# Two-layer expert routing: 49 one-expert tiles and 11 two-block tiles per layer in place of 63 one-expert tiles

### What does this kernel compute?

```python
def _moe_ref(x, w_gate, w1, w2):            # layer 0
    logits = x @ w_gate
    expert_idx = np.argmax(logits, axis=1)
    gate_w = softmax(logits)[np.arange(N), expert_idx]
    for e in range(E):
        mask = expert_idx == e
        h = np.maximum(x[mask] @ w1[e], 0.0)
        out[mask] = gate_w[mask, None] * (h @ w2[e])

def _moe2_ref(x, w_gate, w_output_gate, w1, w2):   # layer 1: the same, and
    eom = 1 / (1 + np.exp(-(x @ w_output_gate)))
    ...
        out[mask] = gate_w[mask, None] * eom[mask, e, None] * ye

# N, D, E, F = 14336, 192, 8, 1024
```

### Which lines change?

Per layer, 49 tiles of 256 rows hold rows of one expert, full tiles only. What is left of each expert goes in 22 blocks of 128 rows, two of them to a mixed tile. In each quad of four tiles from the fifth quad of a layer to its last, the third tile is mixed. Its two blocks have experts of their own, weights in two further slots (the memory of split's and stage's second slots), and hidden runs on 128 columns per block. NT becomes 60, so the tile loop is a whole number of quads. The tables are made in more stages, each expert's padding is stored by SyncE within the first tiles, and the first load of rows waits for the scatters itself rather than for a signal of GpSimd.

```diff
-NT = N // T + E - 1
+WHOLE = N // T - (E - 1)
+MIXED = (N // P + E - 1 - J * WHOLE + 1) // 2
+NT = WHOLE + MIXED
-EARLY = 11
+EARLY = 12
+MIXQ = QUADS - MIXED
+        wslots = [wslot[:, 0, :], wslot[:, 1, :], split[:, 1, :], stage[:, 1, :].bitcast(f16)]
+        def two_blocks(s, v, mix):
+            return mix and v == 1 and s == 0
...
+            def load_blocks(i, x, l):
+                load_rows(blk[0:1, 1, 0, bass.ds(i, 1)], 0, P, x, l, x_loaded[x], meta_loaded[x])
+                load_rows(blk[0:1, 1, 1, bass.ds(i, 1)], 1, P, x, l, x2_loaded, meta2_loaded)
...
                 if late(g, 1):
                     sp.wait_ge(h_done, g * NP)
-            if weights:
                     sp.sem_inc(store_turn, 1)
-                    e = expert(g + 1)
-                    had = None if other else expert(g - 1)
-                    load_next(e, had, 0)
+                    if last + 1 < GT and not (mix and c == 1):
+                        needs.append((expert(g + 1), None if other else expert(g - 1), ahead, 1 - s))
+                for need in needs:
+                    load_next(*need, 0)
                 if last + 2 < GT:
                     if late(g, 1):
                         sp.wait_ge(meta_out, g)
-                    load_x(g + 2, (2 * v + s + 2) % XS, layer_of(g + 2, l))
-                if weights:
+                    if mix and c == 0:
+                        load_blocks(i, 2, l)
+                    else:
+                        load_x(g + 2, (c + 2) % XS, layer_of(g + 2, l))
+                if mix and c < 2:
+                    needs.append((block_expert(i, c), None if head_of_mixed else block_expert(i - 1, c), l, 2 + c))
+                    load_next(*needs[-1], 0)
+                if needs:
                     sp.wait_ge(y_done, g)
                     sp.sem_inc(store_turn, 1)
-                    load_next(e, had, 1)
+                    for need in needs:
+                        load_next(*need, 1)
...
-            sp.wait_ge(pads_stored, 16 * E)
-            sp.wait_ge(routed, 1)
+            for i in range(2 * SLOTS):
+                sp.wait_ge(scat_a[i], 8 * G * len(range(i // 2, STEPS, SLOTS)))
...
+            def columns(slots):
+                return ((0, T, slots[0]),) if slots[0] == slots[1] else ((0, P, slots[0]), (P, P, slots[1]))
...
                     for n, (w, xc) in enumerate(((0, 0), (0, 2), (1, 1), (2, 0))):
-                        last = mm(o, wcol(w), xT[:, x, xc, :], c == 0 and u == 0 and n == 0, n == 3)
+                        for r0, rn, slot in columns(slots):
+                            last = mm(bank[c][:, u * T + r0:u * T + r0 + rn], wslots[slot][:, w * F + f0:w * F + f0 + P],
+                                      xT[:, x, xc, r0:r0 + rn], c == 0 and u == 0 and n == 0 and r0 == 0, n == 3)
...
+            WHOLE0 = (0, 0, NT, T, True, WHOLE)
+            REST0 = (0, MIXQ, 2 * MIXED, P, False, 0)
+            EARLY1 = (1, NT, EARLY, T, True, EARLY)
+            MIDDLE1 = (1, NT + EARLY, NT - EARLY, T, False, MIDDLE)
+            REST1 = (1, QUADS + MIXQ, 2 * MIXED, P, False, 0)
```

More of the change, by code:

```diff
@@ L280, in in_order, with blocks_upto, whole_upto @@
                 one(body, g)
-            for lo, hi, prep in LOOPS[0]:
+            for lo, hi, prep, mix in LOOPS[0]:
                 with eng.Fori(lo, hi) as i:
-                    quad(body, i, prep, 0)
+                    quad(body, i, prep, 0, mix)
             for g in MID:
                 one(body, g)
-            for lo, hi, prep in LOOPS[1]:
+            for lo, hi, prep, mix in LOOPS[1]:
                 with eng.Fori(lo, hi) as i:
-                    quad(body, i, prep, 1)
+                    quad(body, i, prep, 1, mix)
             for g in TAIL:
                 one(body, g)
+        def two_blocks(s, v, mix):
+            return mix and v == 1 and s == 0
+        def blocks_upto(s, v, i, l, mix):
+            if not mix:
+                return l * MIXED
+            return i - (1 + l) * MIXQ + v
+        def whole_upto(k, s, i, l, mix):
+            if s:
+                return k + 1
+            return i + 1 + (1 + l) * MIXQ if mix else k + 1 - l * MIXED
         def routes(g, s, l):
@@ L403, in load_w_part, with load_next @@
+            def load_w_part(e, l, slot, part):
                 cols = (slice(0, W2H), slice(W2H, WCOL))[part]
-                sp.dma_start(wslot[:, s, cols], images[l][bass.ds(e + l, 1), :, cols].rearrange("e p c -> (e p) c")).then_inc(w_loaded[part][s], 16)
-            def loads(g, k, s, v, i, prep, l):
+                sp.dma_start(wslots[slot][:, cols], images[l][bass.ds(e + l, 1), :, cols].rearrange("e p c -> (e p) c")).then_inc(w_loaded[part][slot], 16)
+            def load_next(e, had, l, slot, part):
+                if had is None:
+                    load_w_part(e, l, slot, part)
+                else:
+                    with sp.If(e != had):
+                        load_w_part(e, l, slot, part)
+                    with sp.Else():
+                        sp.sem_inc(w_loaded[part][slot], 16)
@@ L408, in loads @@
+            def loads(g, k, s, v, i, prep, l, mix):
                 last = g if isinstance(g, int) else 0
                 other = isinstance(g, int) and NT <= g + 1 < NT + 2
[L410 to L419, removed]
@@ L421, in loads @@
-                weights = late(g, 1) and last + 1 < GT
-                e = had = None
+                c, ahead = 2 * v + s, layer_of(g + 1, l)
+                head_of_mixed = isinstance(g, int) and i % QUADS == MIXQ
+                needs = []
                 if late(g, 1):
                     sp.wait_ge(h_done, g * NP)
-                if weights:
                     sp.sem_inc(store_turn, 1)
-                    e = expert(g + 1)
-                    had = None if other else expert(g - 1)
-                    load_next(e, had, 0)
+                    if last + 1 < GT and not (mix and c == 1):
+                        needs.append((expert(g + 1), None if other else expert(g - 1), ahead, 1 - s))
@@ L455, in _ @@
                 load_w_part(first[1], 0, 1, part)
+            sp.wait_ge(pads_ready, 1)
             for g in HEAD:
                 one(loads, g)
[L459 to L462, removed]
+                for e in (2 * g, 2 * g + 1):
+                    store_pad(sp, 0, e)
+            with sp.Fori(1, MIXQ) as i:
+                quad(loads, i, False, 0, False)
             sp.wait_ge(table_ready, 2)
+            sp.wait_ge(pads_stored, 16 * E)
+            for g in range(4 * MIXQ, 4 * MIXQ + 4):
+                one(loads, g)
+            with sp.Fori(MIXQ + 1, QUADS - 1) as i:
+                quad(loads, i, False, 0, True)
+            for g in range(NT - 4, NT - 2):
+                one(loads, g)
+            sp.wait_ge(table_ready, 3)
             for v in range(2):
-                sp.wait_ge(scat_p[v], 16 * W2T * (QUADS - 1))
+                sp.wait_ge(scat_p[v], 16 * W2T * (QUADS - 2))
             one(loads, NT - 2)
@@ L468, in _ @@
                 sp.wait_ge(next_stored[part], (32, 16)[part] * (E + 1))
-            for g in range(NT - 1, NT + 5):
+            for g in range(NT - 1, NT + 4):
                 one(loads, g)
@@ L472, in _ @@
             for c in range(E // 2):
-                one(loads, NT + 5 + c)
+                one(loads, NT + 4 + c)
                 for e in (2 * c, 2 * c + 1):
                     store_pad(sp, 1, e)
-            sp.wait_ge(table_ready, 3)
-            sp.wait_ge(pads_stored, 32 * E)
[L478 to L482, removed]
+            sp.wait_ge(table_ready, 4)
+            for v in range(2):
+                sp.wait_ge(scat_p[v], 16 * W2T * (PAIRS // 2))
+            with sp.Fori(QUADS + 2, QUADS + MIXQ) as i:
+                quad(loads, i, False, 1, False)
+            sp.wait_ge(table_ready, 5)
+            sp.wait_ge(pads_stored, 32 * E)
+            for g in range(NT + 4 * MIXQ, NT + 4 * MIXQ + 4):
+                one(loads, g)
+            with sp.Fori(QUADS + MIXQ + 1, 2 * QUADS - 1) as i:
+                quad(loads, i, False, 1, True)
+            for g in range(GT - 4, GT):
                 one(loads, g)
@@ L505, in _, with numbers @@
                                     base=0, pattern=[[1, P]], channel_multiplier=-1)
-            for _, g0, n in STAGES:
-                nc.gpsimd.iota(tidx[:, g0:g0 + n:2], [[1, (n + 1) // 2]], base=0, channel_multiplier=0, allow_small_or_imprecise_dtypes=True)
-                nc.gpsimd.iota(tidx[:, g0 + 1:g0 + n:2], [[1, n // 2]], base=(n + 1) // 2, channel_multiplier=0, allow_small_or_imprecise_dtypes=True)
+            def numbers(dst, n, step, base):
+                return nc.gpsimd.iota(dst, [[step, n]], base=base, channel_multiplier=0, allow_small_or_imprecise_dtypes=True)
+            for g0, n, tail in ((0, 4 * MIXQ, MIXED), (NT, EARLY, 0), (NT + EARLY, 4 * MIXQ - EARLY, MIXED)):
+                even, odd = n // 2 + tail, n // 2
+                if n:
```

(136 more changed lines are left out.)

189 lines of the change are left out of this document (97 added, 92 removed).

### What does the profiler show before the change?

The page is one execution under the profiler, slowest core; times in us unless marked ns, Lnnn a source line. Parts: engine busy times, 40 slices in busy tenths (PEclk is TensorE's granted clock), DMA queues, the critical chain, the costliest instruction groups (busy, mean ns, idle before and its releaser), DMA issues.

```text
span 1339.4 us, 38270 instructions
## 1 busy us (share of the span) xinstructions
PE 1204.8 (90%) x13162; PEld 1081.8 (81%) x13162; DVE 869.5 (65%) x2322; ACT 637.3 (48%) x1126; POOL 450.3 (34%) x480
## 2 busy tenths in 40 slices
PE   3786753399999999999999999999999999999998
PEld 2675652298888888889999989888999989999997
DVE  2798997169999999987777787633343434343432
ACT  2677773046556555554445544333334333333333
POOL 1187878213433434332222222322222222222222
PEclk9667765699999999999999999999999999999999
DMA  8389886736956696545322247356442244262220
GB/s 233 91 274 292 268 245 204 198 65 154 257 148 158 165 244 179 155 112 136 78 53 49 53 111 157 72 147 181 95 107 55 55 107 109 62 162 55 55 53 17
DMA packets 237528, 181.20 MB, mean 135 GB/s; under 512 B 183263, under 2 KB 215675, under 8 KB 233890
## 3 DMA queue, kind: packets, MB, share of 16 engines
q1 hardware_dynamic: 209760, 114.76, 35.9%
q0 software_dynamic: 26096, 64.50, 15.5%
q10 hardware_dynamic: 1618, 1.26, 0.4%
HBM read 79.36 MB, written 70.80 MB: 112 GB/s over the span
## 4 chain that ended last, share of the span: by engine, by line
PE 55%; DVE 18%; issue 11%; DMA 6%; SPq 4%; POOL 2%; ACT 2%; DVEq 1%; POOLq 0%; ACTq 0%
PE bank L795 54%; DMA stage<-in_moe_w 4%; DVE hl L1218 2%; POOL rows L534 2%; DVE am L1025 2%; DVE split L1109 2%; DVE wam L1096 1%; DVE split L1112 1%; DVE xsl L1029 1%; DVE wam L1094 1%; PE bank L800 1%; ACT rowt L646 1%; DMA wslot<-image 1%; DVE rowt L1034 1%; SPq L395 1%
## 5 line engine op out<-in xcount | busy, mean ns | idle before, releaser
L795 PE MATMUL bank<-xT,wslot 128*128 128x256 f16 (+1 forms) x5040 | 596.2, 273 | 44.2 <-DMA xT<-rows 37.2
L1218 DVE SCALAR_TENSOR_TENSOR hl<-bank,hh 128x512 f16<-128x512 f32 x504 | 347.7, 690 | 364.4 <-ACT hh L736 358.8
L795 PE MATMUL bank<-wslot,hh 128*128 128x192 f16 x4032 | 541.3, 247 | 0.0
L736 ACT ACTIVATE hh<-bank 128x512 f16<-128x512 f32 x504 | 300.6, 596 | 502.0 <-PE bank L795 493.6
L795 PEld LDWEIGHTS bank<-xT,wslot 128*128 128x128 f16 (+1 forms) x5040 | 420.4, 97 | 116.1 <-DMA xT<-rows 37.2
L795 PE MATMUL bank<-wslot,hl 128*128 128x192 f16 x2016 | 496.6, 246 | 0.0
L795 PEld LDWEIGHTS bank<-wslot,hh 128*128 128x128 f16 x4032 | 361.5, 98 | 28.4 <-issue 19.8
L556 POOL DMA_INDIRECT rows<-rowt,idxp x126 | 133.6, 1061 | 338.3 <-PE bank L795 209.5
L615 POOL DMA_INDIRECT out_tokens<-y,idxt x126 | 122.8, 975 | 370.3 <-ACT y L748 323.5
L795 PEld LDWEIGHTS bank<-wslot,hl 128*128 128x128 f16 x2016 | 197.3, 98 | 0.0
L534 POOL DMA_INDIRECT rows<-rowab,idxa x96 | 110.3, 1149 | 44.0 <-issue 42.8
(11 more groups left out here) (145 smaller groups left out, 856.3 us busy)
## 6 DMA issues: line engine op xcount, KB each, us to landing
wslot<-image SPq DMA_DIRECT2D x20, 1024.0 KB, 5.4
wslot<-image SPq DMA_DIRECT2D x20, 768.0 KB
image<-split POOLq DMA_DIRECT2D x18, 512.0 KB
image<-split SPq DMA_DIRECT2D x8, 1024.0 KB, 4.4
image<-split POOLq DMA_DIRECT2D x9, 768.0 KB
xw<-in_x SPq DMA_DIRECT2D x4, 1536.0 KB, 11.5
stage<-in_moe_w SPq DMA_DIRECT2D x8, 768.0 KB
image<-split SPq DMA_DIRECT2D x8, 768.0 KB, 6.2
```

What stands on the lines that cost most here:

```text
L736: nc.scalar.activation(hh[:, c, :], bank[c][:, :], ACT.Relu).then_inc(hh_out, 1)
L795: return nc.tensor.matmul(o, a, b_, start=start, stop=stop, skip_group_check=True)
L1218: V.scalar_tensor_tensor(hl[:, c, :], bank[c][:, :], 0.0, hh[:, c, :], ALU.max, ALU.subtract).then_inc(hl_out, 1)
```

### How fast was the old version?

| | |
|---|---|
| Median of three runs | 1338.24 us |
| Profiled execution, own time | 1340.98 us |
| Profiled execution, span | 1339.4 us |
| Mean granted TensorE clock | 0.937 |
| TensorE busy | 1204.8 us (90%) |
| VectorE busy | 869.5 us (65%) |
| ScalarE busy | 637.3 us (48%) |
| GpSimd busy | 450.3 us (34%) |
| Routing and weight preparation ahead of the first expert tile | 0 to 253.5 us |

### What was predicted before the run?

The prediction took TensorE to bound the kernel from its first expert tile on. Its terms summed as 1338 - 50 - 1 + 3 + 16 + 4 + 1 = 1311 us, put at 1309 because stalls may be partly hidden, likely 1292 to 1326.

### Did it help?

The edit hardly moved the run time (+0.24%).

The changed kernel takes 1341.85 us (median of 20 runs, 1337.51 to 1345.53) against 1338.84 us for the kernel before (21 runs); the ratio is 1.0024, 95% interval 1.0014 to 1.0034. Six tiles fewer, and the time rose by 0.2%.

The account below looks back on a forecast made before the run.

Parts of the forecast that it names:

- the tiles removed: Three tiles fewer in each layer, claimed to save 25.9 + 24.2 = 50 us of TensorE time.
- what is added: In both layers: mixed tiles' matmuls 3 us, late expert changes 16, late first-block weights 4, table work 1.
- TensorE bounds the tile loop: From the first expert tile on, TensorE is the bound; a tile removed saves 8.6 us (layer 0) or 8.1 (layer 1).
- A mixed tile's 80 matmuls of 128 columns cost 3 us in all: Hidden matmuls of mixed tiles: 56 ns each against 110 at 256 columns, under 0.2 us a tile, 22 tiles.
- The cost is on SyncE's queue: Second block's weights, issued behind the next tile's rows, come some 4 us late; two expert changes a layer, 16 us.
- The first load of a block slot costs 4 us, like any change: Second block's first load in each layer, counted among two changes a layer, each some 4 us late, 16 us together.
- Late first-block weights 4 us: In the busy preparation stretch, the first block's weights come late, costing 4 us.
- tables 1 us: At both layers' starts, table work on VectorE adds 1 us or so.
- The way to the slow side: Mixed tiles' 128-column matmuls no faster than 256-column: 3.5 us more each, 77 in all, about 1365 us; slower 0.05.

### Why was the prediction wrong?

The prediction was 1309 us (1292 to 1326), faster with a chance of 0.93. Measured was 1341.85 us against 1338.84 us before, slower by 0.2%.

The main cause of the missing gain: SyncE issues row loads, weight loads and their signals in one order, and the changed kernel puts the second block's weights last in it, directly before the mixed tile. Fifteen mixed tiles waited for a mere signal that this slot needs no load, 17.1 us in all, and two, the first of each layer, for weights, 18.1 us. With the second block's weights or signal moved ahead of the row loads, and nothing else, the kernel took 1319.67 us, 22 us less. With only the first weights of the two block slots loaded a quad earlier it took 1324.45 us, 17 us less. With both it took 1309.2 us, faster than before by 2.2%. So 33 us of the loss was order and lead of issue, with no byte and no matmul taken away. That 1309.2 us is the predicted 1309 is luck: it does not have the order that was forecast, and against it the forecast took 10.6 us too much for the tiles removed and 13.5 us too much for what is added (24 us against 10.5).

Point by point:

- *TensorE bounds the tile loop, so three tiles fewer in each layer are worth 50 us.* Half right. With sixty plain tiles a layer, the rest rows left out, the kernel took 1298.68 us, 39.4 us less. Layer 1 gave 26.8 us for the 24.2 expected. Layer 0 gave 14.3 for 25.9: with sixty tiles the eleventh tile (tile 10) took 13.8 to 15.2 us instead of 8.8 in all six kernels measured, as VectorE waited about 5 us for a preparation load (in the changed kernel it took 13.7 us to land, a like load in the kernel before 7.3). In the kernel before, DMA was busy for 0.71 of the time from 340 to 440 us, where this tile lies; the stretch was priced as if its waits would not move.
- *A mixed tile's 80 matmuls of 128 columns cost 3 us in all.* Right in kind, and if anything less. A mixed tile that waits for nothing takes 8.17 us against 8.10 in layer 1, and 8.60 against 8.53 in layer 0; the tile before it, in which its first bank falls, takes 8.13 against 8.10. That is 0.10 us each, about 2 us for 22.
- *The cost is on SyncE's queue: the second block's weights come about 4 us too late where its expert changes, twice a layer, 16 us.* This is the step that failed. The queue was read rightly and its length nearly (the one set of row loads read took 4.1 us; in layer 1 a set takes 3.1 to 3.4, and the six of a mixed tile 7.1 from first to last where 8 was said), but the lateness was charged only to tiles whose expert changes. The kernel waits for a count on a semaphore in every mixed tile, and where nothing is loaded SyncE itself raises that count, from the same late place. Fifteen mixed tiles waited for that signal, 17.1 us in all, with no transfer at all in the second block's slot. Its expert changed only once in each layer, at the first mixed tile, not twice.
- *The first load of a block slot costs 4 us, like any change.* Too little. They come together, 3.6 MB within about two tiles of use, and in layer 0 beside the preparation's transfers: waits of 12.2 and 5.8 us, and 23 us over those tiles once the lower clock behind them is counted.
- *Late first-block weights 4 us, tables 1 us.* Too little. The last mixed tile of layer 1 comes 5.7 us late: the tile before it has a new expert too, and the second part of that tile's weights is issued only behind the six row loads of the mixed tile and 1 MB for its first block. It takes 6.95 us from issue to use, and TensorE waits 3.9 us for it:

```profile
1304.78 0.34 SPq L436 DMA_DIRECT2D split<-image  x1
1306.00 0.34 SPq L436 DMA_DIRECT2D wslot<-image  x1
```

  The tile with layer 1's first tables takes 12.6 us for 8.8, where the kernel before had such a tile of 10.6; with sixty plain tiles and the same tables it took 10.9, so not all of it is the tables' cost.
- *The way to the slow side, 128-column matmuls no faster than 256-column ones.* It did not happen. In a mixed tile they start every 55 ns, against 110 ns with 256 columns. The time ended on the other side through the queue, which the prediction had named, and priced at 20 us.

What is added, matmuls, queue and tables, was estimated at 24 us. Against sixty plain tiles (where the tables stay) the changed kernel takes 43 us more, and the one with both moves 10.5 us more.

The rival cause, that the 28 MB more of weights crowd the DMA queues, is wrong for these 33 us and not wrong as such. With both moves and every block load behind the first of a layer made unconditional, 48 MB more (44 loads of 1.8 MB instead of 18), the kernel took 1396.14 us: the mixed tiles of layer 1 between the first and the last then came 4.2 to 4.9 us late (in place of 0), because two slots' loads were issued within 3 us, 3 to 6 us ahead of use. That is the lateness of some 4 us a change that the prediction reckoned, met here in tiles where the load is really made. With both moves and only changed experts loaded, TensorE was full in layer 1 (1060 to 1160 us) at 129 GB/s. What counted here was how far ahead of use a load was issued and how much was issued with it; the runs do not part the two.

What stays open: why the preparation load at tile 10 takes longer with sixty tiles was not tried. Weight loads of the tiles are issued at 333.3 and 339.2 us in the changed kernel and at 343.7 and 350.3 us in the kernel before, so they stand near it in both. The order of loads ahead of the last mixed tile was not tried by itself either.

### What carries over to other kernels?

When a transfer is made conditional in this way, the branch without it raises the semaphore, and that signal waits its turn in the issuing engine's program like a transfer; price it in every tile, not only where data moves. Put what the next consumer needs first in an in-order queue, and the loads that have a tile or more of slack behind it. Three tiles fewer paid in full in layer 1, and little more than half in layer 0, where other waits came in: time the smaller kernel without the added part first, and the ceiling is known.

### What did the runs show of the hardware?

- Two streams of 128-column matmuls, each with a new weight and alternating between two weight buffers, start every 55 ns at a granted clock of 1.00. Kernel after, layer 1 (start, length, operation):

```profile
1108.14 0.22 PE L841 MATMUL bank<-xT,split 128*128 128x128 f16 x1 [1.76 <-SPq L445]
1108.19 0.22 PE L841 MATMUL bank<-xT,stage 128*128 128x128 f16 x1
...
1108.97 0.22 PE L841 MATMUL bank<-xT,stage 128*128 128x128 f16 x1
```

  Sixteen starts span 0.83 us (the rows left out are alike). That is half of the 110 ns of 256 columns: the weight loads were hidden at this size too. The Trainium skill, page "VectorE: DVE Perf Modes", section on the TRN2 errata, gives a matmul as the larger of 60 cycles and 6 plus its columns at 2.4 GHz; for 128 columns that is 56 ns, and the trace agrees with 55.
- A long wait at the head of the mixed quads costs twice. Kernel after, around the 12.2 us wait:

```profile
418.00:422.00 4.00, 1.39 (x19) 1.21 (x16) 2.75 (x5) 1.44 (x3) 0.55 (x1) 1.00 1.03 376
422.00:426.00 4.00, 0.00 (x0) 0.00 (x0) 1.75 (x1) 0.00 (x0) 0.00 (x0) 0.53 1.18 329
426.00:430.00 4.00, 0.00 (x0) 0.00 (x0) 0.00 (x0) 0.00 (x0) 0.37 (x1) 0.50 1.19 268
430.00:434.00 4.00, 2.39 (x28) 2.22 (x30) 0.00 (x0) 0.00 (x0) 0.00 (x0) 0.50 0.97 328
434.00:438.00 4.00, 4.00 (x61) 3.74 (x56) 2.85 (x15) 1.23 (x3) 1.04 (x1) 0.76 0.07 25
```

  TensorE stood idle from 419.4 us; the granted clock went from 1.00 to 0.50 (2.4 to 1.2 GHz) and was still there when work came back at 431.6 us, up to some way into the window from 434. The waits of up to 2.1 us for SyncE's signal in layer 1 left the mixed tile behind them at 8.17 us, as long as without a wait.
- Half the rows do not halve the issue: a transposing load holds SyncE's queue for 1.22 us with 128 rows and 1.25 us with 256, a plain load of 768 or 1024 KB for 0.34 us. In the stretch of layer 0 that prepares weights, one transposing load held it for 4.55 us (kernel after, at 342.73 us).
